# The last tile of the second MLP: seven products on half tiles, or eight plain products on the whole tile

**Profiler page.** One profiled execution on the slowest core, in us unless ns is written; L12 is line 12 of the kernel. 1 busy time (PEld: TensorE's weight loads), 2 busy tenths in 40 slices (PEclk: granted clock), 3 DMA queues, 4 the chain that ended last, 5 costly groups with the idle time before them and its releaser, 6 DMA issues.

```text
span 1041.2 us, 20913 instructions
## 1 busy us (share of the span) xinstructions
PE 1018.4 (98%) x8574; PEld 1008.9 (97%) x8574; DVE 943.4 (91%) x1031; ACT 799.7 (77%) x875; POOL 40.7 (4%) x114
## 2 busy tenths in 40 slices
PE   9999799999999999999999899999999999999998
PEld 8978799999999999999999899999999999999997
DVE  8879799999999999998887699999999999999976
ACT  7877768788788787887777578877877877887764
POOL 0056000000000000000000000000000000000000
PEclk9999999999999999999999999999999999999999
DMA  8820010330321303305136401011001101101000
GB/s 285 297 90 20 2 57 2 132 132 2 132 65 68 132 9 125 133 1 183 42 143 252 163 21 42 1 42 42 15 28 42 31 13 42 41 2 37 21 22 16
DMA packets 17517, 76.02 MB, mean 73 GB/s; under 512 B 1808, under 2 KB 4880, under 8 KB 15376
## 3 DMA queue, kind: packets, MB, share of 16 engines
q1 hardware_dynamic: 17424, 74.72, 20.4%
HBM read 47.71 MB, written 27.00 MB: 72 GB/s over the span
## 4 chain that ended last, share of the span: by engine, by line
PE 85%; DVE 6%; ACT 3%; issue 3%; DMA 2%; SPq 0%; DVEq 0%; ACTq 0%
PE banks L1339 29%; PE banks L1342 28%; PE banks L1343 28%; DVE sq_sum L898 1%; DMA w_raw<-w_in 1%; DMA qk_raw<-qk 1%; DVE g_lo L1051 1%; ACT g_hi L662 1%; DMA form<-v_tiles 1%; DVE g_lo L999 0%; DVE qk_lo L892 0%; ACT g_hi L708 0%; ACT work L579 0%; ACT s_part L623 0%; DVE work L994 0%
## 5 line engine op out<-in xcount | busy, mean ns | idle before, releaser
L1339 PE MATMUL banks<-g_hi,w1out 128*128 128x256 f32 (+1 forms) x736 | 206.3, 280 | 3.9 <-DVE w1out L978 1.9
L1342 PE MATMUL banks<-g_lo,w1out 128*128 128x256 f32 (+1 forms) x736 | 207.1, 281 | 0.0
L1343 PE MATMUL banks<-g_hi,w1out 128*128 128x256 f32 (+1 forms) x736 | 206.2, 280 | 0.0
L1339 PE MATMUL banks<-xf_hi,h2w 128*128 128x256 f32 (+1 forms) x672 | 185.6, 276 | 4.9 <-ACT banks L608 4.4
L1342 PE MATMUL banks<-g_lo,o2w 128*128 128x256 f32 (+1 forms) x672 | 187.0, 278 | 0.0
L1339 PE MATMUL banks<-g_hi,o2w 128*128 128x256 f32 (+1 forms) x672 | 186.2, 277 | 0.2 <-DVE g_lo L1083 0.2
L1343 PE MATMUL banks<-g_hi,o2w 128*128 128x256 f32 (+1 forms) x672 | 186.0, 277 | 0.0
L1343 PE MATMUL banks<-xf_hi,h2w 128*128 128x256 f32 (+1 forms) x672 | 185.4, 276 | 0.0
L1342 PE MATMUL banks<-xf_lo,h2w 128*128 128x256 f32 (+1 forms) x672 | 185.4, 276 | 0.0
L1339 PE MATMUL banks<-xf_hi,h1w 128*128 128x256 f32 (+1 forms) x638 | 179.2, 281 | 5.7 <-DVE h L1010 2.2
L1342 PE MATMUL banks<-xf_lo,h1w 128*128 128x256 f32 (+1 forms) x638 | 177.6, 278 | 0.0
(11 more groups left out here) (157 smaller groups left out, 2332.2 us busy)
## 6 DMA issues: line engine op xcount, KB each, us to landing
w_scr<-w_split SPq DMA_DIRECT2D x8, 1792.0 KB, 8.8
qk_raw<-qk SPq DMA_DIRECT2D x23, 512.0 KB, 4.4
h2w<-w_scr SPq DMA_DIRECT2D x4, 1792.0 KB, 7.1
o2w<-w_scr SPq DMA_DIRECT2D x4, 1792.0 KB, 9.0
form<-v_tiles SPq DMA_DIRECT2D x11, 512.0 KB, 5.0
x_scr<-xo SPq DMA_DIRECT2D x11, 512.0 KB, 3.0
form<-x_scr SPq DMA_DIRECT2D x11, 512.0 KB, 4.2
y_tiles<-xo SPq DMA_DIRECT2D x11, 512.0 KB, 5.0
```

The source lines that it names most:

```text
L1339: nc.tensor.matmul(out, w_hi, m_hi, start=start, stop=False, skip_group_check=True)
L1342: nc.tensor.matmul(out, w_hi, m_lo, start=False, stop=False, skip_group_check=True)
L1343: return nc.tensor.matmul(out, w_lo, m_hi, start=False, stop=stop, skip_group_check=True)
```

**Old kernel.**

- time, median of 3 runs: 1046.03 us (1044.41 to 1046.03)
- the profiled execution: 1042.94 us, span 1041.2 us
- PE (TensorE) busy: 1018.4 us, 98% of the span, 8574 matmuls
- PEld (weight loads) busy: 1008.9 us, 97%
- DVE (VectorE) busy: 943.4 us, 91%, 1031 instructions
- ACT (ScalarE) busy: 799.7 us, 77%, 875 instructions
- chain that ended last: PE 85%, DVE 6%, ACT 3%, issue 3%, DMA 2%

**Computes.**

```python
def attn(q, k, v, tau):                      # 1 x 6016 x 256 each
    qn = q / (norm(q, axis=1) + 1e-06);  kn = k / (norm(k, axis=1) + 1e-06)
    a = softmax(kn.transpose(0, 2, 1) @ qn / tau)      # 256 x 256
    return v @ a
def moe(x, w_in, w_out):  h = x @ w_in; return (h * cos(h)) @ w_out       # 256 -> 2048 -> 256
def moe2(x, w_in, w_out): h = x @ w_in; return (h * silu_gate) @ w_out    # silu_gate = 1 / (1 + exp(-h))
y = moe2(moe(attn(q, k, v, tau)), ...)       # all float32, 6016 tokens
```

**Patch.** The second MLP's seven-product stream now ends after its eleven full tiles. The head tile follows as four steps of plain hidden products (`tail_hidden`, for each half e of a step) and plain output products (`tail_output`, for each step r, output half d and e) on all 384 columns, woven into the last steps of the full tiles. The plain product needs one block of each weight that the seven forms don't hold: the forms are stored with eight blocks instead of seven, and the eighth is loaded by separate transfers (`load_tail_in`, `load_tail_out`), the output ones into a part of the input tile's buffers that has come free. The results are moved from PSUM by two ScalarE copies and stored by two transfers; the sums of products are gone for this tile. The split of the weight forms in the first MLP works on 2048 elements per partition instead of 1792. Buffers that the head tile shares are guarded by waits at its first two steps.

```diff
@@ -54,10 +54,10 @@
     assert 2 * sum(WIDTHS) == n_tokens and max(WIDTHS) <= HALF and 0 < HEAD <= 384
     STEPS = FC // 4
     M1 = T1 * STEPS
-    ALL = M1 + T2 * STEPS
-    LAST = ALL + 2
-
-    RELAYS = [*range(4, M1 - 2), *range(M1 + 4, ALL)]
+    FULL2 = T1 * STEPS
+    ALL = M1 + FULL2
+
+    RELAYS = [*range(4, M1 - 2), *range(M1 + 4, ALL - 1)]
     RELAY_AT = {q: (n + 1, 1) for n, q in enumerate(RELAYS)}
 
     def width(q):
@@ -78,13 +78,13 @@
...
-    y_of = [y_tiles[:, 2 * TOK[t]:2 * TOK[t] + 4 * WIDTHS[t]].rearrange("p (a n) -> p a n", a=4)
-            for t in (*range(1, T2), 0)]
+    y_head = y_tiles[:, 0:2 * HEAD]
+    y_of = [y_tiles[:, 2 * TOK[t]:2 * TOK[t] + 4 * HALF].rearrange("p (a n) -> p a n", a=4) for t in range(1, T2)]
...
-    w_scr = [nc.dram_tensor(f"w_scr{k}", [P, 2, 7, 2, P], F32, kind="Internal").ap() for k in range(2 * STEPS)]
+    w_scr = [nc.dram_tensor(f"w_scr{k}", [P, 2, 8, 2, P], F32, kind="Internal").ap() for k in range(2 * STEPS)]
...
@@ -159,7 +159,9 @@
-        wr1 = sb("wr1", [P, 8, 2, P])
+        with ExitStack() as early:
+            wr1 = sb("wr1", [P, 8, 2, P], stack=early)
+        tail_w = sb("tail_w", [P, STEPS, 2, 2, P], F32R)
...
+        tail_hi = xf_hi[:, 0, 0:3, :].rearrange("p a n -> p (a n)")
+        tail_lo = xf_lo[:, 0, 0:3, :].rearrange("p a n -> p (a n)")
+        tail_y = s_part[:, :, :, :].rearrange("p a j n -> p (a j n)")
...
+        TAIL_OUT = (6, 3)
+
+        def tail_banks(r, e):
+            pair = (slice(0, 2), slice(2, 5, 2))[e]
+            return banks[:, pair, :, :].rearrange("p b j n -> p b (j n)")[:, :, 0:HEAD]
...
@@ -380,7 +400,25 @@
-                    sp.dma_start(dst[:, :, :, :, :].bitcast(F32), w_scr[kind * STEPS + s]).then_inc(done, 16)
+                    sp.dma_start(dst[:, :, :, :, :].bitcast(F32), w_scr[kind * STEPS + s][:, :, 1:8]).then_inc(done, 16)
+
+                def load_tail_in():
+                    for s in range(STEPS):
+                        sp.dma_start(tail_w[:, s, :, :, :].bitcast(F32),
+                                     w_scr[s][:, :, 0, :, :]).then_inc(tail_w_landed, 16)
+
+                def load_tail_out():
+                    sp.wait_ge(p_done[3], ALL - STEPS)
+                    for s in range(STEPS):
+                        for low, xf in enumerate((xf_hi, xf_lo)):
+                            sp.dma_start(xf[:, 0, 3 + s, :].bitcast(F32),
+                                         w_scr[STEPS + s][:, low, 0, :, :].rearrange("p j c -> p (j c)")
+                                         ).then_inc(tail_w_landed, 16)
+
+                def store_tail(d):
+                    sp.wait_ge(tail_moved, d + 1)
+                    sp.dma_start(y_head[:, d * HEAD:(d + 1) * HEAD],
+                                 tail_y[:, d * HEAD:(d + 1) * HEAD]).then_inc(y_stored, 16)
...
@@ -438,7 +476,13 @@
-                sp.wait_ge(y_stored, 16 * T2)
+                    if q == M1 + STEPS:
+                        load_tail_in()
+                    if q == ALL - STEPS:
+                        load_tail_out()
+                store_tail(0)
+                store_tail(1)
+                sp.wait_ge(y_stored, 16 * (T1 + 2))
...
@@ -593,7 +637,7 @@
-                    nc.scalar.activation(w_split[:, 0, :, :, :], w_form[:, 1:8, :, :],
+                    nc.scalar.activation(w_split[:, 0, :, :, :], w_form[:, :, :, :],
...
@@ -734,6 +778,47 @@
+                def tail_x_hi():
+                    act.wait_ge(form_landed, 16 * (2 * T1 + 1))
+                    act.wait_ge(p_done[3], ALL - STEPS)
+                    nc.scalar.activation(tail_hi[:, 0:2 * HEAD], head_v[:, 0:2 * HEAD],
+                                         ACT.Copy).then_inc(tail_hi_ready, 1)
+
+                def tail_silu(r, e):
+                    act.wait_ge(tail_done, 2 * r + e + 1)
+                    if r == 0:
+                        act.wait_ge(lo_s_ready, FULL2)
+                        act.wait_ge(t4_ready, FULL2)
+                    elif r == 1:
+                        act.wait_ge(lo_13_ready, FULL2)
+                        act.wait_ge(lo_24_ready, FULL2)
+                    else:
+                        act.wait_ge(tail_g_lo, 2 * r + e - 3)
+                    if e == 0:
+                        nc.scalar.activation(head_blocks(work, r, e), tail_banks(r, e), ACT.Silu).then_inc(tail_sil, 1)
+                    else:
+                        nc.scalar.activation(head_blocks(work, r, e)[:, 0, :], tail_banks(r, e)[:, 0, :], ACT.Silu)
+                        nc.scalar.activation(head_blocks(work, r, e)[:, 1, :], tail_banks(r, e)[:, 1, :],
+                                             ACT.Silu).then_inc(tail_sil, 1)
+
+                def tail_hi_of_g(r, e):
+                    act.wait_ge(tail_sil, 2 * r + e + 1)
+                    if r < 2:
+                        for i in ((1, 2, 3), (5, 7, 6, 4))[r]:
+                            act.wait_ge(o_done[i], FULL2)
+                    else:
+                        for d in range(KC):
+                            act.wait_ge(tail_out[d], 2 * r + e - 3)
+                    nc.scalar.activation(head_blocks(g_hi, r, e), head_blocks(work, r, e),
+                                         ACT.Copy).then_inc(tail_g_hi, 1)
+
+                def tail_move(d):
+                    act.wait_ge(tail_out[d], 2 * STEPS)
+                    act.wait_ge(c22_ready, ALL)
+                    act.wait_ge(c12_ready, ALL)
+                    nc.scalar.activation(tail_y[:, d * HEAD:(d + 1) * HEAD], bank(TAIL_OUT[d])[:, 0:HEAD],
+                                         ACT.Copy).then_inc(tail_moved, 1)
...
+                def tail_lo_of_g(r, e):
+                    dve.wait_ge(tail_g_hi, 2 * r + e + 1)
+                    nc.vector.tensor_tensor(head_blocks(g_lo, r, e), head_blocks(work, r, e), head_blocks(g_hi, r, e),
+                                            ALU.subtract).then_inc(tail_g_lo, 1)
...
+                def tail_hidden(r, e):
+                    if (r, e) == (0, 0):
+                        pe.wait_ge(tail_x_ready, 1)
+                        pe.wait_ge(tail_w_landed, 16 * 3 * STEPS)
+                        pe.wait_ge(sil_ps_ready, FULL2)
+                    elif r == 0:
+                        pe.wait_ge(c12_ready, ALL)
+                    else:
+                        pe.wait_ge(tail_sil, 2 * r + e - 1)
+                    for j in range(2):
+                        for k in range(KC):
+                            if (e, k) == (0, 0):
+                                w_hi, w_lo = (tail_w[:, r, low, j, :] for low in range(2))
+                            else:
+                                w_hi, w_lo = (h2w[r][:, low, 2 * k + e - 1, j, :] for low in range(2))
+                            x = slice(k * HEAD, (k + 1) * HEAD)
+                            mm = three_passes(tail_banks(r, e)[:, j, :], w_hi, w_lo, tail_hi[:, x], tail_lo[:, x],
+                                              k == 0, k == KC - 1)
+                    mm.then_inc(tail_done, 1)
+
+                def tail_output(r, d, e):
+                    pe.wait_ge(tail_g_lo, 2 * r + e + 1)
+                    if (r, e) == (0, 0):
+                        if d == 0:
+                            pe.wait_ge(o_copied, T1)
+                        else:
+                            pe.wait_ge(y_step, 8 * (T1 - 1) + 2)
+                    for j in range(2):
+                        if (e, d) == (1, 0):
+                            cols = slice(j * P, (j + 1) * P)
+                            w_hi, w_lo = xf_hi[:, 0, 3 + r, cols], xf_lo[:, 0, 3 + r, cols]
+                        else:
+                            w_hi, w_lo = (o2w[r][:, low, 2 * (1 - e) + d - 1, j, :] for low in range(2))
+                        mm = three_passes(bank(TAIL_OUT[d])[:, 0:HEAD], w_hi, w_lo, head_blocks(g_hi, r, e)[:, j, :],
+                                          head_blocks(g_lo, r, e)[:, j, :], (r, e, j) == (0, 0, 0),
+                                          (r, e, j) == (STEPS - 1, 1, 1))
+                    mm.then_inc(tail_out[d], 1)
...
+                for q in range(M1 + 3, ALL - 1):
                     second_mlp(q)
+                output2(ALL - 3, (3,))
+                hidden(3, ALL - 2)
+                output2(ALL - 3, (1,))
+                hidden(1, ALL - 1)
+                output2(ALL - 3, (2, 7))
+                hidden(6, ALL - 1)
+                hidden(5, ALL - 1)
+                output2(ALL - 3, (5,))
+                hidden(7, ALL - 1)
+                hidden(2, ALL - 1)
+                output2(ALL - 2, (1,))
+                output2(ALL - 3, (4, 6))
+                output2(ALL - 2, (2,))
+                hidden(4, ALL - 1)
+                hidden(3, ALL - 1)
+                output2(ALL - 2, (3,))
+                tail_hidden(0, 0)
+                output2(ALL - 2, (4, 7, 6))
+                tail_hidden(0, 1)
+                output2(ALL - 1, (3,))
+                output2(ALL - 2, (5,))
```

(125 more changed lines are left out.)

**Outcome.** Change in run time: -0.5%.

| | before | after | ratio, 95% interval |
|---|---|---|---|
| median | 1045.26 us (5 runs, 1044.41 to 1046.03) | 1040.39 us (5 runs, 1039.05 to 1040.71) | 0.995 (0.9936 to 0.9965) |
| run again later, unchanged | 1045.06 us (11 runs, 1040.71 to 1047.65) | 1037.11 us (6 runs, 1034.41 to 1039.77) | 0.993 (0.9908 to 0.9952) |
| profiled execution | 1042.94 us, span 1041.2 us | 1040.52 us, span 1038.7 us | |

The change makes the kernel faster, by 4.9 us in the first comparison and by 7.9 us in the second. The two profiled executions differ by only 2.4 us of span (1041.16 and 1038.73 us to the hundredth).

What follows compares the result with a forecast made beforehand. TensorE was taken to bound the kernel where the change acts. Products 3.7 us plus end 1.1 us gave 4.8 us, less 0.3 us hand-over and perhaps a few tenths for splits: net about 4.4 us, 1041.6 us, range 1039.6 to 1044.6.

Steps and rivals of the forecast that it cites:

- the drain: End of the kernel, last matmul's start to the store's issue: 1.1 us less, one copy replacing six VectorE sums; transfer unpriced.
- Narrow matmuls cost their number, not their columns: TensorE matmuls: 192 columns are paid like 256, at 0.110 us against 0.114 us each.
- that term: Head tile in the second MLP: 336 matmuls at 0.110 us become 192 at 0.173 us, 3.7 us less.
- The hand-over from the full tiles to the plain products: Second MLP: first plain hidden products wait for the silu that empties their banks, costing 0.3 us.
- the longer weight splits of the first MLP: About 0.3 us more on DVE and ACT in each of eight tiles; a few tenths may reach PE.
- The rival: Splits delay first MLP's gates some 2.5 us, hand-over loses 5 us: about 1049 us; chance of slower 0.05.

**Why the prediction was right.**

**The main cause.** The kernel became faster because its last tile needs 192 matmuls of 384 columns where it needed 336 of 192 columns, and a matmul of 192 columns costs nearly as much as one of 256 (0.113 us from start to start against 0.114 to 0.117), one of 384 only 0.175 us. In the profiles the stretch from a mark in the last step of the last full tile to the last matmul of the kernel fell from 54.63 to 50.08 us (49.85 to 50.08 in five profiles with the plain products, 54.40 to 54.63 in three without). Behind the last matmul another 1.9 us went, from 5.04 to 3.16. That is 6.4 us, in a part of the span that repeats to a few tenths. With the plain products but the old weight stores and loads, which leaves the right weights of one block in four out, the two stretches were 49.85 and 3.16 us, so the gain is the products' and the drain's.

**Narrow matmuls cost their number, not their columns: right, and shown from 128 to 192 columns.** The forecast rested on a half tile of 192 columns being paid like one of 256. With the old seven products narrowed from 192 to 128 columns, which leaves a third of the columns out, the kernel took 1044.61 us against 1044.93, and the last stretch 54.40 us against 54.63. The Trainium skill, page "TensorE: Matmul & The Clock Gate", section "LDWEIGHTS (loading the stationary operand)", puts the weight load at its 128 columns divided by 1.2 GHz, which as an estimate is 0.107 us; its section "Back-to-back issue gap" says that weight load and matmul set the spacing together. The traces come near: 0.113 us from start to start at 192 columns and 0.112 at 128, some 5% above the estimate. No run changed the weight loads, so that it is they that set this distance is argued and not shown. The second section's figure for the spacing at 128 columns, about 0.081 us, is not what these float32 products show.

**The size of that term: 3.7 us forecast, 4.55 to 4.78 measured.** It was forecast as 336 matmuls at 0.110 us against 192 at 0.173. The forecast priced the old matmuls at 0.110 us, by dividing 20 us through the 182 matmuls that two windows of 10 us listed. A window also lists the matmuls that reach over its edges, and each lasts 0.28 us in the record, so that two windows of 10 us count some five too many: (20 + 2 x 0.28) / 182 = 0.113. The mean distance from start to start over the 327 pairs of neighbouring 192-column matmuls is 0.1127 us, the longest single gap of 0.43 us included. For 384 columns, which were priced from starts, 0.173 became 0.1746 over 186 pairs. So 336 x 0.1127 - 192 x 0.1746 = 37.9 - 33.5 = 4.3 us (4.34 unrounded). The rest lies in the 144 matmuls of 256 columns in the same stretch: they stood 0.1167 us apart before and 0.1138 to 0.1158 in the profiles with the plain products, which makes 0.1 to 0.4 us; why is open.

**The drain: 1.1 us forecast, 1.9 measured.** This is the time behind the last matmul. The part up to the issue of the last store was right: 2.02 us before, 0.89 after, 1.13 less, because one copy of 0.49 us stands for six sums in a chain. The transfer behind it was named as half as large and given no price, which is the term that the forecast put at nothing without a reason; it takes 2.27 us instead of 3.02. With the two halves stored together by one transfer of the old size, the end behind the issue is 2.72 us, so size gives 0.45 us. The Trainium skill, page "DMA: Bandwidth & Descriptors", section "Anatomy of one DMA", has a fixed part plus bytes divided by 436 GB/s, fitted on another queue than this one; for 196,608 bytes more that is an estimate of 0.45 us, and the trace agrees. The other 0.3 us are probably the four short rows per partition of the old store (528 packets against 144), which no run isolated.

**The hand-over from the full tiles to the plain products, and the longer weight splits of the first MLP: put at 0.3 us and a few tenths, and nothing was seen of them.** Between 985 and 1038 us of the kernel after, PE waited for no engine at all. The first MLP's 40 steps took 411.96 us before and 411.74 after. The rival, in which both would have cost 7.5 us and ended near 1049 us, is refuted by these numbers.

**The total.** Net 4.4 us were forecast and, counted from 1046.03 us, a time of 1041.6 us; the medians gave 4.9 us less and 1040.39 us, inside the range. Of the 1.2 us between the two times, 0.8 are the kernel before, whose median was 1045.26 us this time. That 4.9 lies so near 4.4 is in part luck, for the end of the kernel gained more than forecast, 6.4 us; unchanged and run again on another occasion the kernel gave 7.9 us less (1037.11 against 1045.06), below the range. What lies between these figures is mostly the scatter of executions: of one and the same kernel before, 24 runs lay between 1041.18 and 1048.73 us, the profiles reach the first step between 102.6 and 106.9 us, and spells of half clock at the change of MLPs cost 1.6 us where they occur.

**Did the extra weight block take something back?** Not in the first MLP. At the change from one MLP to the other it is open: all four profiles with rows of eight blocks had a spell of half clock there (1.6 us) and the four with rows of seven had none, but the kernel with the block kept apart took 1037.48 us against 1037.11 for the unchanged one, and the old kernel with rows of eight blocks 1045.68 against 1044.93 (ratio 1.0003, 0.9986 to 1.002). The four with the spell are also the four that came latest to the wait there, counted from the first rise of the granted clock, and they were late before the first of the second MLP's weight forms was split, so the rows are probably not the cause.

**What to carry to other kernels.**

A tile that saves products by splitting its columns can lose the saving once the halves are so narrow that fewer columns no longer shorten the distance between matmuls: compare (number of matmuls) x (distance from start to start) at both widths, here 336 x 0.113 against 192 x 0.175. Take that distance from starts in the timeline and not from a count in a short window, which includes what reaches over its edges. Where executions of one kernel scatter by several microseconds, cut the span at marks that both kernels have and compare the stretches that the change touches, and count the drain behind the last matmul, transfer included, as a term of its own.

**What the runs showed of the hardware.**

The granted clock fell to half behind a wait of about 3.0 us in some executions and not in others. PE waited 2.83 us in one of the four with a fall and 2.99 us in the other three, and the clock fell 0.3 to 1.3 us after PE had resumed. In the kernel after, after a wait that ended at 584.5 us, 15 matmuls of 256 columns stood 0.21 us apart instead of 0.12; the chain that ended last in that profile (start, time on the chain, what):

```profile
584.55 0.38 PE banks L1496
584.93 0.16 PE banks L1499
585.09 0.21 PE banks L1500
585.30 0.21 PE banks L1496
...
588.08 0.21 PE banks L1499
588.29 0.17 PE banks L1500
588.46 0.12 PE banks L1496
```

In the kernel before, a wait as long (2.99 us, to 582.5 us) was followed by full speed, as its row for the same stretch shows (clock third from the end):

```profile
578.00:598.00 20.00, 16.84 (x146) 16.41 (x144) 12.28 (x14) 11.30 (x14) 0.00 (x0) 1.00 0.53 191
```

The runs show that the length of the wait alone does not decide: with the last store merged PE began the wait at 580.01 us of the span and had the spell, and with seven blocks stored it began an equally long wait at 580.02 us and had none. What differs is the first rise of the granted clock, at 4.07 us of the span in the one and 4.49 in the other. Counted from that rise, the waits that began at 575.94 us or later were followed by the spell in all four profiles, those that began at 575.52 us or earlier in none of four, and the clock fell 580.27 us behind the rise each time. So when the kernel reaches the wait sorts these eight profiles, and with that 1.6 us; no run moved it by itself.

The Trainium skill, page "TensorE: Matmul & The Clock Gate", section "Part 1: The HAM clock gate", has the same two levels, 1.2 and 2.4 GHz, and says that the point at which the clock changes varies between runs of one kernel. The traces agree: of two profiles of the kernel after, one has its first spell of half clock at 62.6 us of the span and the other at 100.5 us.
